# A reciprocal computed from logarithm, exponential and one Newton step in the second MLP of a fused kernel

**Trace summary.** One profiled execution on the slowest core, in us unless ns is written; L12 is line 12 of the kernel. 1 busy time (PEld: TensorE's weight loads), 2 busy tenths in 40 slices (PEclk: granted clock), 3 DMA queues, 4 the chain that ended last, 5 costly groups with the idle time before them and its releaser, 6 DMA issues.

```text
span 593.5 us, 8966 instructions
## 1 busy us (share of the span) xinstructions
PE 580.5 (98%) x3027; PEld 484.0 (82%) x3027; DVE 382.4 (64%) x373; ACT 250.7 (42%) x419; POOL 328.2 (55%) x281
## 2 busy tenths in 40 slices
PE   4899999999999999999999999999999999999997
PEld 4799888888888888888888888888888888888886
DVE  4577443433353434444332899998898889898985
ACT  2455211011021101210112767766866766776664
POOL 2400699990000000068888679987677677767673
PEclk9899999999999999999999999999999999999999
DMA  9987433330000000013333000000100000100001
GB/s 183 179 181 152 143 106 107 106 106 21 0 0 0 0 0 0 0 53 101 93 101 103 26 19 0 1 1 1 71 0 0 0 0 0 72 0 1 1 2 71
DMA packets 63480, 29.70 MB, mean 50 GB/s; under 512 B 41312, under 2 KB 57952, under 8 KB 63456
## 3 DMA queue, kind: packets, MB, share of 16 engines
q1 hardware_dynamic: 61104, 29.38, 19.3%
q10 hardware_dynamic: 2352, 0.01, 0.2%
HBM read 26.24 MB, written 3.15 MB: 50 GB/s over the span
## 4 chain that ended last, share of the span: by engine, by line
PE 96%; DMA 2%; SPq 1%; DVE 0%; ACT 0%; issue 0%
PE bank L807 44%; PE bank L749 15%; PE bank L753 15%; PE bank L752 15%; PE bank L698 2%; PE bank L732 2%; PE bank L687 2%; PE bank L724 2%; DMA vt<-in_v 1%; DMA raw_q<-in_q 1%; PE bank L712 1%; PE bank L826 1%; SPq L178 0%; SPq L183 0%; DVE x_lo L448 0%; DVE qs L425 0%
## 5 line engine op out<-in xcount | busy, mean ns | idle before, releaser
L541 DVE RECIPROCAL bank<-bank 128x512 f32<-128x512 f32 x47 | 158.2, 3366 | 1.6
L623 POOL TENSOR_TENSOR w_low<-staged,zero 128x512 f32 x40 | 41.7, 1041 | 178.4 <-PE bank L807 125.8
L331 ACT ACTIVATE g_hi<-bank 128x512 fp32r<-128x512 f32 x48 | 28.8, 599 | 218.7 <-PE bank L807 215.6
L749 PE MATMUL bank<-x_hi,w_low 128*128 (+1 forms) x240 | 93.7, 390 | 0.3 <-DVE x_lo L448 0.3
L752 PE MATMUL bank<-x_lo,w_low 128*128 (+1 forms) x240 | 93.4, 389 | 0.0
L753 PE MATMUL bank<-x_hi,w_low 128*128 (+1 forms) x240 | 93.4, 389 | 0.0
L490 DVE TENSOR_TENSOR g_lo<-bank,g_hi 128x512 fp32r<-128x512 f32 x48 | 33.2, 692 | 89.2 <-ACT g_hi L331 89.2
L658 POOL TENSOR_TENSOR g_lo<-g,g_hi 128x512 fp32r<-128x512 f32 x47 | 60.7, 1291 | 35.4 <-ACT g_hi L331 35.4
L807 PE MATMUL bank<-g_hi,w_low 128*128 128x512 f32 x240 | 78.8, 389 | 0.0
L646 POOL TENSOR_TENSOR upper<-upper,hsq 128x512 f32<-128x512 f32 x48 | 62.1, 1294 | 29.5 <-ACT upper L363 29.2
L807 PE MATMUL bank<-w_low,g_hi 128*128 128x512 f32 x240 | 73.9, 389 | 0.0
(11 more groups left out here) (80 smaller groups left out, 1018.3 us busy)
## 6 DMA issues: line engine op xcount, KB each, us to landing
staged<-in_moe_w_in SPq DMA_DIRECT2D x32, 256.0 KB, 2.6
staged<-in_moe_w_out SPq DMA_DIRECT2D x32, 256.0 KB, 2.6
raw_q<-in_q SPq DMA_DIRECT2D x12, 256.0 KB, 3.9
raw_k<-in_k SPq DMA_DIRECT2D x12, 256.0 KB, 4.6
vt<-in_v SPq DMA_DIRECT2D x12, 256.0 KB, 3.1
out<-staged SPq DMA_DIRECT2D x11, 256.0 KB, 2.2
out<-staged SPq DMA_DIRECT2D x2, 128.0 KB, 2.1
alpha_sb<-in_moe_alpha ACTq DMA_DIRECT2D x1, 8.0 KB, 4.3
```

Source lines behind the costliest of these rows:

```text
L541: nc.vector.reciprocal(den[:, :], den[:, :]).then_inc(dve_t, 1)
L623: pool.tensor_tensor(hi, src, zero[:, :].unsqueeze(1).to_broadcast([P, 1, HB]), ALU.add).then_inc(w_hi_made, 1)
L749: mm = nc.tensor.matmul(ps, hi, xh, start=kc == 0, stop=False)
```

**Old kernel.**

- median of 3 runs: 594.5 us (594.26 to 594.92)
- the profiled execution's own time: 595.19 us
- its span in the trace: 593.5 us
- TensorE matmuls busy: 580.5 us (98%)
- VectorE busy: 382.4 us (64%)
- ScalarE busy: 250.7 us (42%)
- GpSimd busy: 328.2 us (55%)
- mean granted TensorE clock: 0.996

**Task.**

```python
B, H, S, D = 2, 8, 768, 64          # 1536 tokens, model width 512, d_ff 2048
x = _moe_ref(attention(q, k, v))    # first MLP: relu with a learned slope
h = x @ w_in                        # second MLP, 512 -> 2048
P = a[0] + a[1]*h + a[2]*h**2 + a[3]*h**3
Q = 1.0 + abs(b[0])*abs(h) + abs(b[1])*h**2
g = P / (Q + 1e-06)
return g @ w_out                    # 2048 -> 512
```

**Change tried.** The pass that adds 1 + 1e-6 to the scaled absolute value is gone; the logarithm takes that number as its bias. ScalarE computes exp(-ln(Q)) as a guess r. VectorE then makes t = (den + 1 + 1e-6) * r and (t - 2) * r, which is minus the reciprocal, and ScalarE negates the coefficients a once. ScalarE loads one table that holds all its functions as its first instruction.

```diff
+        guess = sb("guess", [P, TT])
...
         @block.scalar
         def _(act):
+            nc.scalar.preload_act_table_set("natural_log_exp_and_others")
...
             nc.scalar.activation(b1_abs[:, :], b_sb[:, 1:2], ACT.Abs).then_inc(b1_made, 1)
+            nc.scalar.activation(a_sb[:, :], a_sb[:, :], ACT.Copy, scale=-1.0).then_inc(b1_made, 1)
+            act.wait_ge(b1_made, 2)
...
                 nc.scalar.activation(babs[:, :], ps, ACT.Abs, scale=b_sb[:, 0:1]
                                      ).then_inc(babs_made, 1)
-                act.wait_ge(babs_made, n - STEPS1 + 1)
-                nc.scalar.activation(babs[:, :], babs[:, :], ACT.Identity, bias=one_eps[:, 0:1]
-                                     ).then_inc(hw_ready, 1)
                 if tile is not None:
                     x2_hi(tile)
                 g_round(n - 1, f - 1, g_ps[(f - 1) % 2] if first else g)
                 nc.scalar.activation(num[:, f % 2, :], ps, ACT.Identity, scale=a_sb[:, 1:2],
                                      bias=a_sb[:, 0:1]).then_inc(h_read, 1)
+                act.wait_ge(q_made, n - STEPS1 + 1)
+                nc.scalar.activation(guess[:, :], den[:, :], ACT.Ln, bias=one_eps[:, 0:1]
+                                     ).then_inc(logged, 1)
+                act.wait_ge(logged, n - STEPS1 + 1)
+                nc.scalar.activation(guess[:, :], guess[:, :], ACT.Exp, scale=-1.0
+                                     ).then_inc(guessed, 1)
...
+            def newton(d, r, done):
+
+                nc.vector.scalar_tensor_tensor(out=d, in0=d, scalar=1.0 + 1e-6, in1=r, op0=ALU.add,
+                                               op1=ALU.mult).then_inc(residue, 1)
+                dve.wait_ge(residue, done)
+                nc.vector.scalar_tensor_tensor(out=d, in0=d, scalar=2.0, in1=r, op0=ALU.subtract,
+                                               op1=ALU.mult).then_inc(dve_t, 1)
+
             def quotient(n, f):
 
                 m = n - STEPS1
-                dve.wait_ge(hw_ready, m + 1)
+                dve.wait_ge(babs_made, m + 1)
...
-                dve.wait_ge(q_made, m + 1)
-                nc.vector.reciprocal(den[:, :], den[:, :]).then_inc(dve_t, 1)
+                dve.wait_ge(guessed, m + 1)
+                newton(den[:, :], guess[:, :], m + 1)
...
             for half in range(2):
                 part = token_half(half)
-                nc.vector.reciprocal(den[:, part], den[:, part]).then_inc(dve_t, 1)
+                newton(den[:, part], guess[:, part], STEPS2 + half)
```

More of the change, by code:

```diff
@@ L150, in build @@
         h_read = sem("h_read")
-        hw_ready = sem("hw_ready")
         upper_made = sem("upper_made")
@@ L155, in build @@
         q_made = sem("q_made")
+        logged = sem("logged")
+        guessed = sem("guessed")
+        residue = sem("residue")
         p_half = sem("p_half")
@@ L559, in _ @@
                 quotient(STEPS - NF + f, f)
-            dve.wait_ge(hw_ready, STEPS2)
+            dve.wait_ge(babs_made, STEPS2)
             nc.vector.scalar_tensor_tensor(out=den[:, :], in0=hsq[:, :], scalar=b1_abs[:, 0:1],
@@ L565, in _ @@
                                            ).then_inc(q_made, 1)
-            dve.wait_ge(q_made, STEPS2)
+            dve.wait_ge(guessed, STEPS2)
             for half in range(2):
                 part = token_half(half)
-                nc.vector.reciprocal(den[:, part], den[:, part]).then_inc(dve_t, 1)
+                newton(den[:, part], guess[:, part], STEPS2 + half)
                 dve.wait_ge(dve_t, STEPS + half)
```

**Outcome.** About level: a run takes 0.3% more time than it did.

The changed kernel takes 596.73 us (median of 12 runs, 595.17 to 598.00) against 594.59 us before (12 runs, 593.27 to 596.08): a ratio of 1.003 with a 95% interval of 1.0017 to 1.0043, so 1.0 to 2.6 us slower. The profiled execution took 596.82 us, its span is 595.1 us.

A forecast was written before the change was run, and what follows sets the result against it. TensorE, busy for 98% of the span, was taken to bound the kernel. Sum: 594.5 + 1.4 (two tile boundaries) + 0.25 (last step) = 596.2 us, range 595.1 to 597.9.

The forecast's parts named there:

- No gain from a cheaper VectorE: VectorE's steps in the second MLP: replacing the 3.37 us reciprocal by two operations of about 0.76 us saves nothing by itself.
- ScalarE still fits into a step: Second MLP: seven ScalarE passes started 0.5 to 0.7 us apart make about 4.4 us of a 5.44 us step.
- The wait at the boundary: Two tile boundaries: 1.35 us ahead of the accumulator copies, 0.65 us slack; TensorE waits about 0.7 us each, 1.4 together.
- The last step: Last step: logarithm and exponential end near 584.45, g starts near 585.4 instead of 585.18, about 0.25 us more.
- ScalarE's lag after the hand-over between the MLPs: After the hand-over between the MLPs: ScalarE falls some 3 us behind and may hold TensorE up there too.
- The start: ScalarE's preamble: it is smaller and hides behind the first loads, with nothing added to the sum.
- The case for a smaller loss: Tile boundaries: functions cheaper than 0.66 us each, wait about 0.3 us, time 595.2 us; within 0.2% had 25%.

**Why the prediction was right.**

The main cause: the logarithm and the exponential stand ahead of the four copies that free the accumulator banks at the two tile boundaries, and TensorE, which bounds the kernel, waits for them there. That costs 1.58 of the 1.75 us by which the stretch from the numerator of ScalarE at the first boundary to its last accumulator copy grew. With the copies put ahead of the two functions, and all else kept, this stretch went from 167.45 to 165.87 us; with two passes that compute nothing put ahead of the copies in the old kernel, it went from 165.70 to 167.28 us.

- **No gain from a cheaper VectorE.** Forecast: none, as TensorE never waits in the second MLP. Right, and measured directly: with the reciprocal left out of the old kernel VectorE was 161 us less busy, the stretch stayed at 165.70 us and the time at 595.28 us beside 595.02 us (ratio interval 0.9992 to 1.0019).
- **ScalarE still fits into a step.** Forecast: seven passes in about 4.4 of 5.44 us. Right: they take 4.36 us by their starts in the step at the second boundary, and the only waits of TensorE for ScalarE in the second MLP are the two at the boundaries. The two functions were priced by an Identity pass, 0.66 us, and take 0.68 and 0.63 us. The Trainium skill, page "ScalarE: Activation LUTs", section "Step-by-step: what each stage is for", says that the rate per element is the same for every function; this trace agrees, as the Identity and the Copy put in the place of the two functions in the old kernel took 0.68 and 0.63 us as well.
- **The wait at the boundary.** Forecast: first copy 1.35 us later, 0.65 us of it slack, so 0.7 us lost per boundary, 1.4 us in all. Measured: copies 1.2 us later (426.50 against 425.28), TensorE 0.75 us later after the first boundary and 0.82 after the second. The place and the mechanism were right. The size was right in part by luck, as two errors nearly cancel: the delay of the copies was taken 0.1 us too large, and the slower first matmuls behind the gap, 0.12 to 0.14 us at each boundary, were left out. The list of waits shows only 1.0 us, because a matmul's row reaches 0.16 us past the start of the next one's slot (0.39 us at a distance of 0.23) and so covers the start of the gap, and because the first matmuls after it come slower: 0.57 us between the starts 427.13 and 427.70, before 0.45. For the first boundary 0.46 + 0.16 + 0.12 = 0.74 us, nearly the 0.75. Why the matmuls behind a gap come slower, and why the second boundary costs 0.07 us more, no run shows.
- **The last step.** Forecast: the first half of g starts about 0.25 us later behind the numerator pass, as it waits for logarithm, exponential and two half-width operations (585.4 against 585.18 is 0.22; the sum took 0.25). Measured: that half starts 0.16 us later (2.97 against 2.81 us behind the start of the numerator pass), and TensorE enters the last step 0.17 us later. The order of the chain was right. It was taken a little too long: the exponential ends 2.00 us behind the start of the numerator pass, where the forecast had 2.08. Before, this half waited 0.95 us for GpSimd's numerator and not for the reciprocal. With the copies moved ahead and the exponential of the last step made by halves the 0.17 us were gone, and the stretch was back at 165.70 us.
- **ScalarE's lag after the hand-over between the MLPs.** Named as a danger, not counted. ScalarE's fourth round of the second MLP began at 343.08 instead of 341.84 us, and TensorE did not wait. Rightly left out.
- **The start.** Forecast: the work added ahead of the loops hides. The single table load, 1.28 us, moved from 3.10 to 0.81 us, and ScalarE's first copy of the attention starts at 7.61 us, before at 7.59. Nothing of the loss is there. That the two traces are 0.02 us apart at the first boundary (424.61 and 424.59) proves less, as the opening of one kernel alone varies by more.

The forecast was 596.2 us and the measured time 596.73. The terms as sized by the traces give 594.6 + 1.58 + 0.17 = 596.3 us; the remaining 0.4 us are inside the interval of 1.0 to 2.6 us and no run ties them to the change. They may lie in the starting value: 31 other runs of the old kernel have a median of 595.02 us, and with 1.75 us on top that is 596.77 us. The case for a smaller loss did not come about, as the two functions took 0.68 and 0.63 us and not much less than 0.66. Its 595.2 us also left out the last step; with the forecast's own 0.25 us it would have been about 595.4.

**What to carry to other kernels.**

Where one engine is busy for 98% of the span, a change elsewhere is judged by its order in the queues: find the few places where the full engine waits for a late hand-over (here the first of four accumulator copies, with 0.65 us of slack) and ask what the change puts ahead of them. Work whose result is wanted later goes behind the copies that free a buffer now; here that alone gave 1.58 us back. An engine's saved time, 94 us here, is worth nothing until the bounding engine is seen to wait for it.

**What the runs showed of the hardware beside that.**

The runs of one kernel spread over about 3 us (593.39 to 596.59 us in 31 runs before), more than the effect. The traces differ in the attention's opening. The windows of two profiles follow. The first is of the changed kernel with the accumulator copies moved ahead of the two functions, the second of the old kernel with two useless passes ahead of the copies; their programs differ in the first 300 us only in the preamble of ScalarE (busy us and instructions of PE, PEld, DVE, ACT, POOL, then the granted clock, DMA share, GB/s):

```profile
15.00:20.00 5.00, 2.21 (x37) 2.03 (x38) 2.38 (x4) 0.63 (x2) 4.64 (x5) 1.00 1.35 218
15.00:17.50 2.50, 0.00 (x0) 0.00 (x0) 1.61 (x3) 0.63 (x2) 2.32 (x3) 1.00 1.35 218
```

```profile
15.00:20.00 5.00, 1.83 (x26) 1.48 (x23) 1.98 (x3) 0.75 (x2) 4.64 (x5) 0.68 1.35 218
15.00:17.50 2.50, 0.24 (x6) 0.00 (x1) 1.00 (x2) 0.75 (x2) 2.32 (x3) 0.86 1.35 218
17.50:20.00 2.50, 1.59 (x20) 1.47 (x22) 0.98 (x2) 0.00 (x0) 2.32 (x3) 0.50 1.35 218
```

Between 15 and 20 us TensorE was busy for only 2.2 us in the one and 1.8 us in the other. In the first execution the granted clock stayed at 1.00. In the second it began to fall between 15 and 17.5 us (a mean of 0.86), where TensorE worked for 0.24 us, and from 17.5 to 20 us it was 0.50, the lower level of 1.2 GHz. In the first execution TensorE did not work at all from 15 to 17.5 us and its clock did not fall, so the idle time alone does not tell the two apart, and what does stays open. The first product of the first MLP starts at 63.5 us in the first and at 66.0 us in the second, and at the first boundary they are still 2.5 us apart (423.11 and 425.60).

The mean clock of a run tells the cases apart. The 31 runs of the old kernel have medians of 593.79 us at a mean clock of 1.000 (6 runs), 595.02 at 0.996 to 0.997 (19 runs) and 596.06 at 0.994 (6 runs). At 0.996 to 0.997 the changed kernel has 596.82 us (7 runs), 1.8 us more than the old one, though its runs are not of the same series; with the copies moved ahead it is 595.12 us (4 runs). The 1.8 us agree with the 1.75 us of the trace better than the 2.1 us between the plain medians do.
